# Two routed feed-forward layers after agent attention: the second layer's down projection with the tokens as stationary operand

## The chip, the cores and the metric

The kernel runs on one core of one Trainium2 chip. The metric is the device time of one execution in microseconds; the median of 3 runs of the kernel before is 1658.73 us (1657.83 to 1666.64). Times in the profile are microseconds of one profiled execution.

## The reference

Three layers follow one another, on 22,912 tokens of 128 numbers (2 batches of 11,456), all in float32.

```python
def _attn_ref(q, k, v, agents):            # 49 agents, D = 128
    a2k = sm(agents, k)                    # softmax over 11456 keys
    agent_v = a2k @ v
    q2a = sm(q, agents)                    # softmax over 49 agents
    return q2a @ agent_v

def _moe2_ref(x, w_gate, w1, w2):          # E = 8 experts, F = 1024
    logits = x @ w_gate
    expert_idx = np.argmax(logits, axis=1)
    gate_w = softmax(logits)[chosen]
    for e in range(E):
        mask = expert_idx == e
        h = np.maximum(x[mask] @ w1[e], 0.0)      # up projection, 128 -> 1024
        out[mask] = gate_w[mask, None] * (h @ w2[e])   # down projection, 1024 -> 128
```

The first feed-forward layer is the same but for its gate, which takes the cosine between token and expert embeddings divided by tau. The output of the second one is the output of the kernel.

## The kernel before, in words

The kernel is written engine by engine: each engine has its own program, its order is the order of the code, and semaphores couple the programs. There is no scheduler. It has three attention passes (k, v, q; up to about 455 us) and then two feed-forward stages, called m = 0 and m = 1 in the code.

Tokens are routed by writing: the attention's last pass, and the first feed-forward stage, scatter each token's row (128 numbers, its gate factor and its token number) by an indirect DMA of GpSimd (`scatter`, L491) into a table in HBM in which each expert has its region. A feed-forward stage reads this table in groups of G = 512 rows of one expert. There are at least SURE = 44 groups and at most 52 in a stage; here each stage runs 46. All weights lie in SBUF as a high and a low fp16 part, and activations are split likewise into a high part (ScalarE) and a low part (VectorE), so each product is made of three fp16 products.

One group s, by engine:

- SP: `load_group` (L398 to L400) reads the group's rows into `xin`, of which there are two. It waits for `f.meta`, which VectorE raises when it no longer needs the buffer.
- TensorE: `x_transposes` (L1326), four fp32 transposes of x; `up` (L1346 to L1348), eight chunks of 128 hidden units, three products of 512 columns each; `down` (L1356 to L1358), eight chunks, the weights stationary and 512 tokens streamed, all added up in bank 4. `body` weaves them: the down products of chunks 6 and 7 are made in the next group's body. `post` (L1335) transposes the sums, which come out as columns of tokens, back to rows; in the first stage four gate products (L1338) and the ranks (L1268 to L1272) follow.
- ScalarE: ReLU and high part `hh` (L673), `x_high` (L645), `y_copy` (L650: the sums from PSUM to `yT`), `post_rows` (L663: scales the rows by the gate factor and puts them where the scatter reads them), and in the first stage squares, exponentials and, in the first 32 groups, the high part of the second stage's weights.
- VectorE: low part `hl` (L1128), `x_low` (L1059), the routing arithmetic of the first stage (`post_3` to `post_7`), the token numbers as indices (L1109), `meta_copy` (L1063 to L1068: gate factors and token numbers of the group, from `xin` to `meta`), and in the first 32 groups of the first stage absmax, scale and low part of the second stage's weights (L735, L751).
- GpSimd: four scatters per group, then a wait until they landed (L511), which raises `free`; in the first 32 groups of the first stage also the loads of the second stage's weights.

PSUM banks 0 to 3 are used in turn by the up chunks, 4 by the down sums, 5 by the x transposes, 6 by the output transposes, 7 by gate and ranks. A chunk's bank is written again four chunks later; the wait for `hlo` in `down` is also what makes that safe.

## Time and profile before

| what | value |
|---|---|
| median of 3 runs | 1658.73 us |
| profiled execution, its own time | 1663.49 us |
| its span, first to last instruction | 1661.4 us |
| busy: TensorE / VectorE / ScalarE / GpSimd | 88% / 66% / 57% / 35% |
| chain that ended last | PE 26%, VectorE 25%, DMA 18% (of it arena<-sorted 15%), issue 16% |
| an up or down product of 512 columns, 736 of each line | 379 to 381 ns from start to modelled end |
| a ReLU of ScalarE (L673) | 601 ns |
| a low part of VectorE (L1128) | 688 ns |
| DMA over the span | 72 GB/s |

Products of TensorE overlap: their shown length is longer than the distance between two starts. So the work of TensorE is read from distances between starts, and the period of a stage from the distances between the starts of an instruction that occurs once per group. `arena` is the memory in which `xin`, `xh`, `xl`, `hh`, `hl`, `yT` and the rows to be scattered lie; `ps` is PSUM; `sorted` is the table in HBM; `posi` holds the scatter's indices.

### The profile page before, as it was taken

To read this page: it belongs to the slowest core of one execution; us is meant where nothing else is said; L and a number is where in the kernel's file an instruction comes from. 1 tells how busy PE (TensorE), PEld (TensorE's weight loads), DVE (VectorE), ACT (ScalarE), POOL (GpSimd) and SP (SyncE) were. 2 spreads that over 40 slices of the span, in tenths; PEclk is the share of its full clock that TensorE was granted. 3 is DMA by queue.
4 is the path that set the end of the run, shared out by engine and by line. 5 is a ranking of instruction groups with operands and counts; after the bars stand their busy time and mean duration, and the time that the engine had idled before them with its cause. 6 is when DMAs were issued, how large, how long until landed. Compare 5 with 4: busy or idle time off the path is not lost.

```text
span 1661.4 us, 36575 instructions
## 1 busy us (share of the span) xinstructions
PE 1469.1 (88%) x8056; PEld 873.2 (53%) x8057; DVE 1092.7 (66%) x4578; ACT 949.6 (57%) x2624; POOL 584.5 (35%) x653
## 2 busy tenths in 40 slices
PE   5877799988499999999999999779999999999995
PEld 4875688878244445444444555434444444444442
DVE  2665499999667777777777676645555555555553
ACT  2643377777356666666666666535555555556553
POOL 2011167777623333333332233213232333333332
PEclk7878776676699999999999999989999999999998
DMA  4657533332311212121211111121111111111111
GB/s 124 184 164 221 167 98 100 108 99 74 109 33 52 64 51 68 56 66 49 64 51 39 38 48 42 40 74 50 40 51 38 51 38 48 40 49 42 47 50 30
DMA packets 76378, 118.54 MB, mean 71 GB/s; under 512 B 13999, under 2 KB 37785, under 8 KB 76329
## 3 DMA queue, kind: packets, MB, share of 16 engines
q1 hardware_dynamic: 52649, 63.22, 14.5%
q0 software_dynamic: 22528, 52.65, 10.1%
q10 hardware_dynamic: 1152, 2.13, 0.4%
q8 instruction: 17, 0.28, 0.1%
q14 instruction: 32, 0.26, 0.1%
HBM read 77.59 MB, written 41.54 MB: 72 GB/s over the span
## 4 chain that ended last, share of the span: by engine, by line
PE 26%; DVE 25%; DMA 18%; issue 16%; ACT 7%; DVEq 3%; SPq 3%; POOL 1%; ACTq 1%; POOLq 0%
DMA arena<-sorted 15%; PE ps L1326 4%; ACT arena L673 3%; PE ps L1348 3%; PE ps L1346 3%; PE ps L1347 3%; PE ps L1356 3%; PE ps L1358 3%; PE ps L1357 3%; DVE arena L1128 3%; SPq L398 3%; PE ps L1218 3%; DVEq L1063 2%; ACT arena L663 2%; DMA wst<-in_moe_w 2%
## 5 line engine op out<-in xcount | busy, mean ns | idle before, releaser
L1128 DVE SCALAR_TENSOR_TENSOR arena<-ps,arena 128x512 f16<-128x512 f32 x736 | 496.9, 688 | 336.4 <-ACT arena L673 332.5
L673 ACT ACTIVATE arena<-ps 128x512 f16<-128x512 f32 x736 | 442.1, 601 | 409.8 <-PE ps L1348 400.7
L491 POOL DMA_INDIRECT sorted<-arena,posi x368 | 359.3, 976 | 491.4 <-DVE posi L912 361.1
L491 POOL DMA_INDIRECT out<-arena,posi x188 | 182.6, 971 | 384.4 <-ACT arena L663 324.9
L1356 PE MATMUL ps<-arena,W 128*128 128x512 f16 x736 | 278.9, 379 | 13.7 <-DVE arena L1128 11.3
L1346 PE MATMUL ps<-arena,W 128*128 128x512 f16 x736 | 280.7, 381 | 7.3 <-issue 4.3
L1348 PE MATMUL ps<-arena,W 128*128 128x512 f16 x736 | 280.7, 381 | 0.0
L1347 PE MATMUL ps<-arena,W 128*128 128x512 f16 x736 | 280.6, 381 | 0.0
L1358 PE MATMUL ps<-arena,W 128*128 128x512 f16 x736 | 278.9, 379 | 0.0
L1357 PE MATMUL ps<-arena,W 128*128 128x512 f16 x736 | 278.9, 379 | 0.0
L1218 PE MATMUL ps<-agT,kT 128*128 128x98 f32 x720 | 125.2, 332 | 17.6 <-ACT kT L558 17.3
L1218 PEld LDWEIGHTS ps<-agT,kT 128*128 128x128 f32 x720 | 118.3, 248 | 21.2 <-ACT kT L558 19.4
L1356 PEld LDWEIGHTS ps<-arena,W 128*128 x736 | 75.7, 103 | 85.5 <-issue 22.5
L1346 PEld LDWEIGHTS ps<-arena,W 128*128 x736 | 72.2, 98 | 92.2 <-issue 12.2
L1348 PEld LDWEIGHTS ps<-arena,W 128*128 x736 | 72.3, 98 | 88.1 <-issue 2.1
L591 ACT ACTIVATE arena<-ps 128x128 f32<-128x128 f32 x368 | 95.9, 273 | 37.5 <-PE ps L1338 30.9
L1358 PEld LDWEIGHTS ps<-arena,W 128*128 x736 | 71.9, 98 | 84.9
L1347 PEld LDWEIGHTS ps<-arena,W 128*128 x736 | 72.3, 98 | 81.4 <-issue 1.6
L1326 PE MATMUL ps<-ident,arena 128*128 128x128 f32 x376 | 62.3, 289 | 56.3 <-DMA arena<-sorted 56.0
L663 ACT ACTIVATE arena<-ps,t 128x128 f32<-128x128 f32 x376 | 107.0, 375 | 4.5 <-POOLq L511 4.5
L1357 PEld LDWEIGHTS ps<-arena,W 128*128 x736 | 71.9, 98 | 65.2
L1326 PEld LDWEIGHTS ps<-ident,arena 128*128 128x128 f32 x376 | 40.6, 143 | 101.0 <-DMA arena<-sorted 80.2
(196 smaller groups left out, 2076.1 us busy)
## 6 DMA issues: line engine op xcount, KB each, us to landing
arena<-sorted SPq DMA_DIRECT2D x96, 260.0 KB, 2.7
wst<-in_moe_w POOLq DMA_DIRECT2D x32, 512.0 KB, 4.7
kring<-in_k SPq DMA_DIRECT2D x44, 256.0 KB, 3.0
vring<-in_v SPq DMA_DIRECT2D x44, 256.0 KB, 3.5
kring<-in_q SPq DMA_DIRECT2D x44, 256.0 KB
sorted<-arena,posi POOLq DMA_INDIRECT x368
out<-arena,posi POOLq DMA_INDIRECT x188, 2.3
sorted<-padrow SPq DMA_DIRECT2D x9, 260.0 KB, 3.6
```

The source lines that it names most:

```text
L491: pool.indirect_dma_start(target, bass.IndirectOffsetOnAxis(ap=posi[0:n, slot, c:c + 1], axis=0), rows[slot][0:n, c, 0:width], None, bound ...
L663: last = act.activation(rows[0][:, c, 0:D], ps[:, 6, c * D:(c + 1) * D], ACT.Copy, scale=scale)
L673: act.activation(hh[c], ps[:, c % 4, :], ACT.Relu).then_inc(f.hhi, 1)
L1128: STT(hl[c], ps[:, c % 4, :], 0.0, hh[c], ALU.max, ALU.subtract).then_inc(f.hlo, 1)
L1218: last = mm(ps[:, bank, c * B * A:(c + 1) * B * A], kT[:, u.slot2, c * P:(c + 1) * P], agT[:, :, :].rearrange("p b a -> p (b a)"), start=T ...
L1326: last = tr(ps[:, 5, c * P:(c + 1) * P], xin[slot][:, c, 0:D], ident[:, :])
L1346: mm(out, wh, xh[j], start=True, stop=False)
L1347: mm(out, wh, xl[j], start=False, stop=False)
L1348: mm(out, wl, xh[j], start=False, stop=True).then_inc(f.hps, 1)
L1356: mm(out, wh, hh[c], start=c == 0, stop=False, skip_group_check=True)
L1357: mm(out, wl, hh[c], start=False, stop=False, skip_group_check=True)
L1358: last = mm(out, wh, hl[c], start=False, stop=c == FCH - 1, skip_group_check=True)
```

## The change

Four parts, all in the feed-forward stages.

1. In the second stage `down` makes, per chunk, four blocks of 128 tokens, and for each three products: the tokens' hidden values (128 x 128) are the stationary operand and 128 columns of weights are streamed. The sums come out as rows of tokens in bank 4; `post`, `y_copy` and `yT` are not used in this stage. `post_rows` reads bank 4 and moves from the seventh chunk to the second, the index copy from the seventh chunk to the fourth. The down products of chunks 0 and 1 move behind the up products of chunk 4.
2. Gate factors and token numbers go through a second small buffer, `meta_next`. It is filled for the group ahead (`meta_fetch`), and copied to `meta` a group later (`meta_shift`). `f.meta`, on which SP's loads wait, is raised by the fetch.
3. The second stage's weights are staged (in the first stage's first 32 groups) under one set of semaphores, with the two buffers used in turn; VectorE's absmax and low part are split in halves of 512 columns; the low part's halves stand behind chunks 5 and 6.
4. The loop over the first 32 groups is unrolled by two instead of by four on ScalarE and VectorE.

```diff
+            def next_reduce(i):
+                wait_apart(pool, (FF[1].wam[0], i + 1))
+                pool.partition_all_reduce(wsc[:, 2:3], wsc[:, 0:1], P,
+                                          bass.bass_isa.ReduceOp.max).then_inc(FF[1].war[0], 1)
...
-                        wait_apart(pool, (FF[1].wlo[part // 2], e + 1))
+                        i = e * 2 + part // 2
+                        wait_apart(pool, (FF[1].wlo[0], i * 2 + 2))
                         with pool.If(e < E - 1):
-                            w_load(pool, 1, part // 2, nc.s_assert_within(
+                            wait_apart(pool, (FF[1].wld[0], i * 16 + 32))
+                            next_load(pool, part // 2, nc.s_assert_within(
...
-                        if c == 1:
+                        if c == 1 and m == 0:
                             y_copy(s)
+                        if c == 1 and m == 1:
+                            post_rows(s)
...
-                        if c == 6:
+                        if c == 6 and m == 0:
                             post_rows(s)
...
+            def next_low(i, half):
+                f = FF[1]
+                if half == 0:
+                    dve.wait_ge(f.whi[0], i + 1)
+                STT(next_part(i, 1, half), next_stage(i, half), wsc[:, 4:5], next_part(i, 0, half),
+                    ALU.mult, ALU.subtract).then_inc(f.wlo[0], 1)
...
-                def meta_copy(s, j):
-
-                    e = dve.value_load(tab[0:1, m, 4, bass.ds(s, 1)], min_val=0, max_val=E - 1)
+                def meta_fetch(s, j):
+
+                    e = dve.value_load(tab[0:1, m, 4, bass.ds(s, 1) if not isinstance(s, int) else slice(s, s + 1)],
+                                       min_val=0, max_val=E - 1)
+                    fch(TS(meta_next[:, :, 0], xin[j][:, :, D], cexp[:, m, bass.ds(e, 1)], None, ALU.mult))
+                    dve.tensor_copy(meta_next[:, :, 1], xin[j][:, :, D + 1]).then_inc(f.meta, 1)
+
+                def meta_shift(s):
+
+                    dve.wait_ge(f.meta, s + 2)
                     if m == 1:
                         dve.wait_ge(r.k, s + 1)
                         dve.wait_ge(r.pos, s + 2)
-                    fch(TS(meta[:, :, 0], xin[j][:, :, D], cexp[:, m, bass.ds(e, 1)], None, ALU.mult))
-                    dve.tensor_copy(meta[:, :, 1], xin[j][:, :, D + 1]).then_inc(f.meta, 1)
-
+                    else:
+                        fch.wait()
+                    fch(dve.tensor_copy(meta[:, :, :], meta_next[:, :, :]))
+                    fch.wait()
...
-                        if c == 6 and part in (1, 3):
-                            w_low(1, part // 2, e)
+                        if c in (5, 6) and part == 1:
+                            next_low(e, c - 5)
...
-                        if c == 6:
+                        if c == (6, 3)[m]:
                             post_6(s)
                         if c == 7:
                             post_7(s)
-                            meta_copy(s, j)
+                            meta_shift(s)
+                            meta_fetch(s + 1, 1 - j)
...
+                def rows_down(s, wh, wl, c):
+
+                    if c == 0:
+                        pe.wait_ge(r.rows, s + 1)
+                    pe.wait_ge(f.hlo, s * FCH + (c + 1))
+                    for t in range(4):
+                        out, at = ps[:, 4, t * D:(t + 1) * D], slice(t * P, (t + 1) * P)
+                        mm(out, hh[c][:, at], wh, start=c == 0 and t == 0, stop=False, skip_group_check=True)
+                        mm(out, hh[c][:, at], wl, start=False, stop=False, skip_group_check=True)
+                        last = mm(out, hl[c][:, at], wh, start=False, stop=c == FCH - 1, skip_group_check=True)
+                    if c == FCH - 1:
+                        last.then_inc(r.x, 1)
...
                     post(s)
-                    down(s + 1, ew, 0)
+                    if m == 0:
+                        down(s + 1, ew, 0)
                     x_transposes(s + 1, 1 - j, s * 8 + (16 if j == 0 else 24))
-                    down(s + 1, ew, 1)
+                    if m == 0:
+                        down(s + 1, ew, 1)
                     for c in range(4, FCH):
+                        if m == 1 and c == 4:
+                            pe.wait_ge(f.hlo, (s + 1) * FCH + 1)
                         up(s, j, ew, c)
+                        if m == 1 and c == 4:
+                            down(s + 1, ew, 0)
+                            down(s + 1, ew, 1)
                         down(s + 1, ew, c - 2)
```

How the order of the instructions moves. TensorE, second stage, from the last up product of chunk 3 to the x transposes, before (L1335 the output transposes, L1356 to L1358 a down chunk, L1326 the x transposes):

```order
L1348 MATMUL ps<-arena,W 128x512
L1335 MATMUL ps<-ident,arena 128x128 [waits r2_pos,r2_rows,f1_ysb]
L1335 MATMUL ps<-ident,arena 128x128 x3
L1354 ISA
L1356 ISA [waits f1_hlo]
L1356 MATMUL ps<-arena,W 128x512
L1357 ISA
L1357 MATMUL ps<-arena,W 128x512
L1358 MATMUL ps<-arena,W 128x512
L1324 REGISTER_ALU
L1326 MATMUL ps<-ident,arena 128x128 [waits f1_xin1]
L1326 MATMUL ps<-ident,arena 128x128 x3
```

The same place now (L1421 the last up product, L1397 the x transposes, L1419 to L1421 the up products of chunk 4, L1430 the first down product):

```order
L1421 MATMUL ps<-arena,W 128x512
L1395 REGISTER_ALU
L1397 MATMUL ps<-ident,arena 128x128 [waits f1_xin0]
L1397 MATMUL ps<-ident,arena 128x128 x3
L1472 ISA
L1419 ISA [waits f1_hlo]
L1419 MATMUL ps<-arena,W 128x512
L1420 MATMUL ps<-arena,W 128x512
L1421 ISA
L1421 MATMUL ps<-arena,W 128x512
L1426 REGISTER_ALU
L1430 ISA [waits f1_hlo,r2_rows]
```

The output transposes with their three waits are gone, and the x transposes follow the up products directly; the first down chunk comes behind them and waits for the scaled rows (r2_rows), since it writes the bank that they are read from.

VectorE, first stage, the end of a group, before (L912 the indices, L1063 the expert's number, L1067 and L1068 the meta copy that releases `xin`):

```order
L908 TENSOR_TENSOR arena<-t 128x4 [waits f0_ch]
L912 TENSOR_TENSOR posi<-t 128x4
L1063 ISA
L1063 TENSOR_LOAD tab
L1063 ISA x2
L1067 ISA
L1067 TENSOR_SCALAR meta<-arena,cexp 128x4
L1068 COPY meta<-arena 128x4
```

The same place now (L973 the indices, L1137 the shift, L1124 the expert's number, L1126 and L1127 the fetch for the next group):

```order
L969 TENSOR_TENSOR arena<-t 128x4 [waits f0_ch]
L973 TENSOR_TENSOR posi<-t 128x4
L88 REGISTER_ALU [waits f0_meta]
L1137 COPY meta<-meta_next 128x8 [waits f0_ch]
L88 REGISTER_ALU
L1124 ISA [waits f0_ch]
L1124 TENSOR_LOAD tab
L1124 ISA x2
L1126 ISA
L1126 TENSOR_SCALAR meta_next<-arena,cexp 128x4
L1127 COPY meta_next<-arena 128x4
```

A copy and two waits for VectorE's own instructions are added, and what reads `xin` now reads the group ahead.

ScalarE, second stage, around the row scaling (L673 a ReLU, L663 the scaling), before, where it follows the seventh ReLU of a group:

```order
L673 ACTIVATE arena<-ps 128x512 [waits f1_hps]
L672 REGISTER_ALU
L673 ACTIVATE arena<-ps 128x512 [waits f1_hps]
L663 ACTIVATE arena<-ps,t 128x128 [waits r2_free,r2_k,r2_x]
L663 ACTIVATE arena<-ps,t 128x128 x3
L672 REGISTER_ALU
L673 ACTIVATE arena<-ps 128x512 [waits f1_hps]
```

Now (L705 a ReLU, L694 the scaling), where it follows the second:

```order
L705 ACTIVATE arena<-ps 128x512 [waits f1_hps]
L689 REGISTER_ALU
L694 ACTIVATE arena<-ps,t 128x128 [waits r2_free,r2_k,r2_x]
L694 ACTIVATE arena<-ps,t 128x128 x3
L704 REGISTER_ALU
L705 ACTIVATE arena<-ps 128x512 [waits f1_hps]
L704 REGISTER_ALU
L705 ACTIVATE arena<-ps 128x512 [waits f1_hps]
```

Its waits are the same by name; behind it now stand the ReLUs of chunks 2 and 3.

## Rows read from the trace of the kernel before

**Rows 1.** Busy time per stretch: us, busy per engine (instructions), PEclk, DMA share, GB/s
```profile
467.00:894.00 427.00, 397.64 (x2200) 206.64 (x2198) 331.50 (x1311) 274.16 (x752) 140.55 (x156) 1.00 0.20 56
...
1115.80:1632.00 516.20, 503.51 (x2463) 244.21 (x2464) 291.24 (x570) 298.56 (x616) 169.98 (x176) 1.00 0.16 44
```

**Rows 2.** Instructions of L1326 in three stretches: duration ns min/median/max, first and last start
```profile
L1326 PE MATMUL ps<-ident,arena x128: 272/273/332, 478.4 to 894.3; 128*128 128x128 f32 x128
...
L1326 PE MATMUL ps<-ident,arena x48: 272/273/330, 893.9 to 1036.0; 128*128 128x128 f32 x48
...
L1326 PE MATMUL ps<-ident,arena x180: 272/273/331, 1115.9 to 1633.1; 128*128 128x128 f32 x180
...
  DMA arena<-sorted: 45.6, 86
```

**Rows 3.** Timeline, second stage: start us, us, engine, line, instruction
```profile
1210.25 0.38 PE L1356 MATMUL ps<-arena,W 128*128 128x512 f16 x1
...
1219.96 0.60 PE L1335 MATMUL ps<-ident,arena 128*128 128x128 f32 x4
1220.40 0.38 PE L1356 MATMUL ps<-arena,W 128*128 128x512 f16 x1
...
1210.25 0.10 PEld L1357 LDWEIGHTS ps<-arena,W 128*128 x1
```

**Rows 4.** Chain of waits in the second stage: start us, us, what
```profile
1217.61 0.25 DVE meta L1068
1217.97 0.27 SPq L398
1218.68 2.60 DMA arena<-sorted
1221.33 0.66 PE ps L1326 x4
```

**Rows 5.** Timeline of TensorE, first stage, one group
```profile
700.68 0.38 PE L1348 MATMUL ps<-arena,W 128*128 128x512 f16 x1
701.66 0.39 PE L1356 MATMUL ps<-arena,W 128*128 128x512 f16 x1 [0.60 <-DVE arena L1128]
...
703.61 0.60 PE L1335 MATMUL ps<-ident,arena 128*128 128x128 f32 x4
...
704.86 0.38 PE L1356 MATMUL ps<-arena,W 128*128 128x512 f16 x1
```

**Rows 6.** Timeline of TensorE, first stage, the rank products
```profile
711.49 0.18 PE L1268 MATMUL ps<-oh,upper 128*128 128x32 bf16 x1
...
711.59 0.18 PE L1272 MATMUL ps<-cum,ones 128*128 128x32 bf16 x1
711.62 0.38 PE L1346 MATMUL ps<-arena,W 128*128 128x512 f16 x1
```

**Rows 7.** Timeline of VectorE, first stage, the group before
```profile
695.13 0.69 DVE L1128 SCALAR_TENSOR_TENSOR arena<-ps,arena 128x512 f16<-128x512 f32 x1 [2.07 <-ACT arena L673]
...
698.89 1.28 DVE L751 SCALAR_TENSOR_TENSOR W<-wst,wsc,W 128x1024 f32 x1
...
702.58 0.23 DVE L1067 TENSOR_SCALAR meta<-arena,cexp 128x4 f32<-128x4 f32 x1 [0.64 <-issue]
```

**Rows 8.** Timeline of ScalarE and GpSimd, second stage, and the landing time of scatters
```profile
1203.13 1.14 ACT L663 ACTIVATE arena<-ps,t 128x128 f32<-128x128 f32 x4
...
1209.00 0.97 POOL L491 DMA_INDIRECT out<-arena,posi  x1 [0.30 <-issue]
...
1219.28 0.97 POOL L491 DMA_INDIRECT out<-arena,posi  x1 [1.45 <-issue]
...
out<-arena,posi POOLq DMA_INDIRECT x188, 2.3
```

**Rows 9.** Timeline of TensorE and VectorE at the kernel's end
```profile
1642.24 0.38 PE L1358 MATMUL ps<-arena,W 128*128 128x512 f16 x1
...
1645.99 0.17 DVE L1109 CAST posi<-meta 128x4 int32<-128x4 f32 x1 [2.62 <-POOLq L511]
```

More of the change, by code:

```diff
@@ L310, in w_load, with next_stage, next_part, next_load @@
             eng.dma_start(t if w == 0 else t.rearrange("p (c d) -> p c d", d=D), src).then_inc(FF[m].wld[w], 16)
+        def next_stage(i, half=None):
+            h = F if half is None else F // 2
+            return wst[:, bass.ds((i % 2) * F + (half or 0) * h, h)]
+        def next_part(i, part, half=None):
+            h = F if half is None else F // 2
+            return W[:, bass.ds(i * (2 * F) + (W_M + part * F + (half or 0) * h), h)]
+        def next_load(eng, w, e):
+            src = w_src(1, w)(bass.ds(e, 1) if not isinstance(e, int) else slice(e, e + 1))
+            t = wst[:, w * F:(w + 1) * F]
+            eng.dma_start(t if w == 0 else t.rearrange("p (c d) -> p c d", d=D), src).then_inc(FF[1].wld[0], 16)
         def w_part(m, w, part, eoff):
@@ L688, in _ @@
                 if m == 0:
-                    with act.Fori(0, 4 * E, 4) as s:
-                        for j in range(4):
-                            body(s + j, j % 2, j, s // 4)
+                    with act.Fori(0, 4 * E, 2) as s:
+                        for j in range(2):
+                            body(s + j, j, j, s // 2)
                 with act.Fori(4 * E if m == 0 else 0, SURE, 2) as s:
@@ L1158, in _ @@
                 x_low(0, 0)
+                fch.at, fch.n = None, 1
+                meta_fetch(0, 0)
                 if m == 0:
                     base = ch.n
[L1161 to L1167 removed]
+                    with dve.Fori(0, 4 * E, 2) as s:
+                        i = s // 2
+                        ch.at, ch.n = i * 5 + base, 0
+                        for j in range(2):
+                            body(s + j, j, j, i)
+                        assert ch.n == 5
+                    ch.at, ch.n = None, base + 10 * E
                 with dve.Fori(4 * E if m == 0 else 0, SURE, 2) as s:
@@ L1176, in _ @@
                             body(s + 1, 1)
[L1177 removed]
+                fch.at, fch.n = total * KB + 2, 0
                 fch.wait()
[L1179 removed]
+                dve.wait_ge(f.meta, total + 2)
                 for post in (post_3, post_4, post_6, post_7):
```

82 lines of the change are left out of this document (52 added, 30 removed).

## The prediction

> **What bounds the kernel now.** I read the stages first (granted clock and busy time by stretch), then the start times of one recurring instruction, then who is waited for, then the chain of waits. The two feed-forward stages hold some 1,200 of the 1,661 us, and in their steady parts TensorE is granted its full clock and is busy 93 to 98% of the time [rows 1]. Both work in groups of 512 rows, and each group has exactly one block of four transposes of x (L1326), so the steps between these blocks are the period of the loop. Four records make a block; the last of them starts 0.4 us after the first. In the first stage with weights being prepared there are 31 steps from 478.4 to 893.9, 13.40 us each; without weights 11 steps to 1035.6, 12.88 us; in the second stage 44 steps from 1115.9 to 1632.7, 11.75 us [rows 2].
>
> What of a step is TensorE's own work? From 1210.25 to 1219.96 it starts 45 products of 512 columns without a gap: 0.2158 us each. Transposing the output takes 1219.96 to 1220.40, 0.44; the four x transposes cost the same when they need not wait [rows 3]. A second-stage step therefore holds 48 x 0.2158 + 0.44 + 0.44 = 11.24 us of work, and 0.5 us of waiting for x: the x transposes show idle time released by the DMA in front of nearly every block [rows 2], and the chain says how it arises: VectorE copies the meta columns at the end of its group, only then SP issues the load into the same buffer, the load takes 2.6 us and the transposes start on its landing [rows 4]. In the first stage the gate product and ranks join (703.61 to 704.86 for output transposes and gate, 711.49 to 711.62 for ranks): 10.36 + 1.25 + 0.44 + 0.13 = 12.18 us of work [rows 5, 6]. So both stages are bound by TensorE plus one late load.
>
> **The change part by part.** *Earlier loads.* The meta columns of the next group are read into a second buffer as soon as that group's x_low is done, so the release of an x buffer comes a whole group earlier (in the code, the load of s+2 is issued at the end of body s-1 instead of body s). A load of 2.6 us then has more than 11 us; the DMA wait goes in both stages. I price the added VectorE copy at 0.25, like the meta copy L1068 in the chain [rows 4], and its two waits at some 0.1 each; it hides where VectorE is idle, which is 2.07 us ahead of the fifth chunk of a group [rows 7].
>
> *First stage.* Without weights the step falls to the work of 12.18: 11 x 0.70 = 7.7 us. With weights one stall is left. TensorE's last up product before it starts at 700.68, so ends at 700.90, and the next down product starts at 701.66: 0.76 us for VectorE, which from 695.13 on works without a pause, 6.5 us, through its chunk, the small operations, x_low and the 1.28 us weight operation L751 [rows 5, 7]. The change cuts L751 in two halves and puts one ahead of x_low, but all of it still stands before the same last chunk, so the stall stays, once per two groups. Step (24.36 + 0.76) / 2 = 12.56, and 0.1 on top for VectorE's new copy and the halves' fixed costs (the reduction L735 is likewise halved): 12.65. Saved 31 x 0.75 = 23.3 us. What is late next is VectorE: the DMA wait that goes (0.5 to 0.9 us a group) and some 0.4 us of new work come out of its 2.07 us of idle time, so cover is left but not much.
>
> *Second stage, the products.* 24 products of 512 columns become 96 of 128 with 96 weight loads; the output transposes (0.44) and the copy to yT leave. The streamed columns are the same number, 12,288; the question is the price p of one short product with its own stationary load. Bounds: from below, a quarter of 0.2158 is 0.054. From above, the rank products: five products of 8 to 32 columns, each with a 128x128 stationary load, start from 711.49 to 711.59 and the product after them at 711.62, 0.026 each [rows 6]; if the load were not hidden it would add those 0.026: 0.080. A straight line between 0.026 for 32 columns and 0.2158 for 512 gives 0.064 at 128. I take 0.056, near the lower end: the load for the next product starts together with the running one (L1357's load at 1210.25, the start of L1356's product) [rows 3], and the rank rows show that 0.026 us after such a load begins its product can start; 0.026 fits inside the 0.054 of a 128-column stream. The rank rows also add onto the same bank back to back, as three products per block now do. A step becomes 24 x 0.2158 + 96 x 0.056 + 0.44 = 5.18 + 5.38 + 0.44 = 11.00; saved 44 x 0.75 = 33 us, of which 22 is the wait that goes and 11 the layout itself.
>
> The Trainium skill speaks against this term: TensorE: Matmul & The Clock Gate, section "Back-to-back issue gap", says that in a sustained stream of load and product pairs a product of 128 columns takes about 81 ns. With that figure, an estimate from the page, the second-stage step would be 13.4 us and the whole change slower. The same sentence gives about 131 ns for 512 columns, where this trace has 215.8, so here the measurement disagrees with half of it.
>
> *Second stage, the new ring of waits.* ScalarE now scales the rows at its second chunk, VectorE writes the indices at its fourth, and both wait for the same "free" from the previous scatter. So: scaling 1.14 (1203.13), two more ReLUs of 0.6 each, VectorE's chunk 0.69 and the index cast, about 3.3 us; then GpSimd, whose fourth scatter starts 4.73 us after the scaling ends at 1204.27, and lands in 2.3: 7.0 [rows 8]. 10.3 us in all, against a step of 11.00. It hides with 0.7 us to spare; before, scaling and cast stood side by side and the ring was 1.14 + 7.0 = 8.1.
>
> *Weight staging of the second stage's weights* in the first: one semaphore family in place of two, same order, same two buffers, same two groups per part; the first two loads are now one after the other, in the attention part where GpSimd has no scatter yet. I cost it at nothing; if that cover were missing it would be one landing, some 5 us, once.
>
> *The end.* The last group's scaling waited for the last-but-one scatter: the index cast starts at 1645.99 after 2.62 us of waiting for GpSimd, while TensorE's last product starts at 1642.24 [rows 9]. The earlier indices start that scatter about 4 us sooner in its group, and the yT copy and transposes are gone, so the scaling can start near 1642.6: 3.4 us.
>
> **The sum.** 7.7 + 23.3 + 33 + 3.4 = 67.4 us. With waits of half a microsecond gone, small ones come to light; I allow 0.07 us on each of 86 steps, 6 us. 61 us remain. The profiled execution took 1663.5 us (span 1661.4), so 1602.5; it lies 4.8 us above the median of the runs, 1658.7, which gives 1598.
>
> **Rivals.** (1) The stationary load is not hidden, p = 0.080. For it: no row shows short fp16 products in a long stream, and five rank products may be too few to show what a run of 36 does. Against it: the load's start in [rows 3] and the 0.026 of [rows 6]. It decides from p of about 0.070 on, where 96 x 0.014 x 44 = 59 us eats everything saved; at 0.080 it costs 96 x 0.024 x 44 = 101 us: 1699, slower than before. (2) The second stage gains nothing and stays at 11.7: either p is the straight line's 0.064 (96 x 0.008 x 44 = 34 us), or the ring of waits is over 11 us. For it: one scatter in [rows 8] took 1.45 us longer to issue than its neighbours' 0.30, and the ring has only 0.7 us to spare. Against: that happens rarely, and the ring then recovers. 1598 + 33 = 1631. (3) VectorE becomes the bound of the first stage, so that its loads come early but its step stays: 1598 + 31 = 1629. For it: 6.5 us of unbroken VectorE work from 695.13 and the 0.64 us it sits while it reads the expert number before L1067, which stays and moves behind another wait [rows 7]. Against: 2.07 us of idle time.
>
> **How the numbers follow.** Forecast 0.72, rival 1 0.11, rival 2 0.11, rival 3 0.06. A measurement of this kernel tells about 0.5% (8 us) from no change. Faster: 0.86, from the forecast and rivals 2 and 3, less 0.03 for mixtures of rival 2 with part of rival 1 that end near zero, which is "same"; slower 0.11. Range: below, p = 0.054 (8 us) and no allowance (6 us), so 1584; above it takes in rivals 2 and 3 with some spread, 1640. Rival 1 is left out.
>
> **What will show it.** Steps between blocks of x transposes: 12.65 (first stage with weights), 12.2 (without), 11.0 (second). No idle time from the DMA before them. Twelve products of a block starting 0.056 apart; 0.080 there is rival 1. Idle time of the row scaling before GpSimd's release in every group, and a step equal to the ring, is rival 2. Down products waiting for VectorE in both kinds of groups of the first stage is rival 3. The forecast fails if the step of the second stage is above 11.3 or that of the first with weights above 13.

## The result and the profile after

The changed kernel takes 1592.55 us (median of 4 runs, 1591.48 to 1595.62) against 1659.81 us for the kernel before, measured beside it: a ratio of 0.959 with an interval of 0.956 to 0.962, or 67.3 us less. Predicted were 1598 us, with a range of 1584 to 1640. The profiled execution took 1593.15 us, 70.3 us less than the profiled one of before.

From the page of the changed kernel: the span, TensorE's row, the granted clock in 40 slices, the shares of the chain, and two of the costliest groups (out<-in xcount | busy us, mean ns of one | idle time ahead of them and who ended it).

```profile
span 1591.5 us, 43322 instructions
...
PE 1422.9 (89%) x11180; PEld 978.6 (61%) x11181; DVE 1090.4 (69%) x4722; ACT 918.0 (58%) x2577; POOL 585.9 (37%) x653
...
PEclk7888888886689999999999999969999999999998
...
PE 65%; DVE 19%; issue 8%; DMA 3%; ACT 2%; POOL 1%; DVEq 1%; SPq 0%; ACTq 0%; POOLq 0%
...
L1419 PE MATMUL ps<-arena,W 128*128 128x512 f16 x736 | 281.0, 382 | 8.3 <-issue 4.2
...
L1430 PE MATMUL ps<-W,arena 128*128 x1472 | 260.8, 219 | 4.1 <-ACT arena L694 2.1
```

The chain of waits tells the change best: DMA holds 3% of it where it held 18%, and TensorE 65% where it held 26%. TensorE's share of busy time went from 88 to 89% only; it does less work in less time, so that figure hides what happened. L1430 is one of the three lines of the new short products.

The same three stretches by busy time, clock and DMA as in [rows 1], placed where those stages now lie:

```profile
core 0: us, PE busy (x) PEld busy (x) DVE busy (x) ACT busy (x) POOL busy (x), PEclk, DMA share, GB/s
478.00:878.00 400.00, 390.93 (x2191) 206.65 (x2190) 335.19 (x1377) 270.86 (x745) 140.70 (x156) 1.00 0.22 60
...
1090.00:1540.00 450.00, 447.88 (x5062) 333.41 (x5061) 260.54 (x570) 249.51 (x528) 159.63 (x164) 1.00 0.16 48
```

In the second stage TensorE is now busy for 447.88 of 450 us at its full clock: nothing but its own work is left; of the 2.1 us that are missing nearly all is the one wait told of below, under the indices at the second chunk.

The x transposes (L1397, before L1326) were the place of the wait in [rows 2]. All of them in the two stages from 473.8 us on:

```profile
L1397 PE MATMUL ps<-ident,arena x368: 272/273/447, 473.8 to 1566.0; 128*128 128x128 f32 x184
its engine sat idle before it (us, times) until:
  issue: 8.6, 3
  DMA arena<-sorted: 7.7, 1
```

The 45.6 us in 86 waits for the DMA of [rows 2] have gone but for one of 7.7 us. That one is the first block of the second stage, which waits for the first stage to end and is no part of a loop. The steps between blocks, from the starts of these transposes:

| part | step before | predicted | step after |
|---|---|---|---|
| first stage with weights, 31 steps | 13.40 | 12.65 | 12.17 and 13.08 in turn, mean 12.64 |
| first stage without, 11 steps | 12.88 | 12.18 | 12.17 |
| second stage, 44 steps | 11.75 | 11.00 | 10.98; once 13.51; the last two 12.49 and 11.21 |

The question on which the change hung was the price of a short product. TensorE in the second stage, three up products of 512 columns and then short ones (start us, duration, line):

```profile
1142.10 0.38 PE L1421 MATMUL ps<-arena,W 128*128 128x512 f16 x1
1142.32 0.22 PE L1430 MATMUL ps<-W,arena 128*128 x1
1142.37 0.22 PE L1431 MATMUL ps<-W,arena 128*128 x1
1142.43 0.22 PE L1432 MATMUL ps<-W,arena 128*128 x1
1142.48 0.22 PE L1430 MATMUL ps<-W,arena 128*128 x1
...
1142.93 0.22 PE L1432 MATMUL ps<-W,arena 128*128 x1
1142.99 0.38 PE L1419 MATMUL ps<-arena,W 128*128 128x512 f16 x1
```

Read the starts, not the durations: each row lasts 0.22 us, yet twelve of them take 1142.32 to 1142.99, so 0.056 us apiece, each with a stationary block of its own. A step is then 24 x 0.2158 + 96 x 0.056 + 0.44 = 10.99 us, and the trace has 10.98.

**Where the 70.3 us are.** By the starts of the blocks, the span of the profiled execution shrank by 69.9 us:

| part of the span | us less | predicted |
|---|---|---|
| up to the first block of the first stage | 3.7 | 0 |
| two steps from there to the start of the 31 | 0.9 | not priced |
| first stage with weights, 31 steps | 23.8 | 23.3 |
| first stage without, 11 steps | 7.8 | 7.7 |
| the stage's exit and the change to the second stage | 1.3 | not priced |
| second stage, 44 steps | 29.6 | 33 |
| from the last block to the end | 2.9 | 3.4 |

The first row is mostly not the change's. The first block starts at 455.42 us in the trace of before and at 451.75 in that of after, but a second execution of the same changed kernel has it at 453.90, and the experiments below, which leave the attention passes as they are, spread it over 447.3 to 454.1. From 200 to 300 us, in the attention passes, the granted clock was 0.70 in the trace of before, 0.84 in that of after and 0.71 in the second execution. The execution of before was also a long one, 3.7 us over its median, where that of after is 0.6 us over its own. Without these 3.7 us the traces differ by 66.2 us, and the medians by 67.3.

The 29.6 us of the second stage fall short of the 33 although its step is 10.98 where 11.00 was worked out: the step of 13.51 cost 2.5 us, and the last two 1.7.

### The profile page after: what moved, and what is told of

Its sections match the earlier page's. It is cut to its first block, busy times and chain, and to the rows that moved or that the text cites. A ratio compares the mean times of both kernels' runs of the same rounds, so it can differ in the third digit from the quotient of the medians.

```text
span 1591.5 us, 43322 instructions
## 1 busy us (share of the span) xinstructions
PE 1422.9 (89%) x11180; PEld 978.6 (61%) x11181; DVE 1090.4 (69%) x4722; ACT 918.0 (58%) x2577; POOL 585.9 (37%) x653
## 3 DMA queue, kind: packets, MB, share of 16 engines
q1 hardware_dynamic: 52649, 63.22, 15.2%
q0 software_dynamic: 22528, 52.65, 10.6%
## 4 chain that ended last, share of the span: by engine, by line
PE 65%; DVE 19%; issue 8%; DMA 3%; ACT 2%; POOL 1%; DVEq 1%; SPq 0%; ACTq 0%; POOLq 0%
PE ps L1419 9%; PE ps L1421 9%; PE ps L1420 9%; PE ps L1430 5%; PE ps L1431 5%; PE ps L1432 5%; PE ps L1445 4%; PE ps L1447 4%; PE ps L1446 4%; PE ps L1397 3%; PE ps L1286 3%; PE ps L1411 2%; DMA wst<-in_moe_w 2%; DVE arena L1197 1%; PE ps L1408 1%
## 5 line engine op out<-in xcount | busy, mean ns | idle before, releaser
L1197 DVE SCALAR_TENSOR_TENSOR arena<-ps,arena 128x512 f16<-128x512 f32 x736 | 493.3, 686 | 233.8 <-ACT arena L705 221.5
L705 ACT ACTIVATE arena<-ps 128x512 f16<-128x512 f32 x736 | 434.3, 603 | 361.5 <-PE ps L1421 356.0
L1419 PE MATMUL ps<-arena,W 128*128 128x512 f16 x736 | 281.0, 382 | 8.3 <-issue 4.2
L1421 PE MATMUL ps<-arena,W 128*128 128x512 f16 x736 | 280.9, 382 | 0.0
L1420 PE MATMUL ps<-arena,W 128*128 128x512 f16 x736 | 280.9, 382 | 0.0
L1430 PE MATMUL ps<-W,arena 128*128 x1472 | 260.8, 219 | 4.1 <-ACT arena L694 2.1
L1432 PE MATMUL ps<-W,arena 128*128 x1472 | 260.8, 219 | 0.0
L1431 PE MATMUL ps<-W,arena 128*128 x1472 | 260.7, 219 | 0.0
L1430 PEld LDWEIGHTS ps<-W,arena 128*128 128x128 f16 x1472 | 144.0, 98 | 37.0 <-issue 4.8
L1431 PEld LDWEIGHTS ps<-W,arena 128*128 128x128 f16 x1472 | 144.0, 98 | 32.3
L1445 PE MATMUL ps<-arena,W 128*128 128x512 f16 x368 | 139.4, 379 | 10.3 <-DVE arena L1197 7.9
L1432 PEld LDWEIGHTS ps<-W,arena 128*128 128x128 f16 x1472 | 144.0, 98 | 0.0
L1447 PE MATMUL ps<-arena,W 128*128 128x512 f16 x368 | 139.5, 379 | 0.0
L1446 PE MATMUL ps<-arena,W 128*128 128x512 f16 x368 | 139.4, 379 | 0.0
L1286 PE MATMUL ps<-agT,kT 128*128 128x98 f32 x720 | 119.4, 321 | 20.8 <-ACT kT L588 19.5
L1286 PEld LDWEIGHTS ps<-agT,kT 128*128 128x128 f32 x720 | 112.6, 238 | 24.5 <-ACT kT L588 21.6
L1421 PEld LDWEIGHTS ps<-arena,W 128*128 x736 | 72.4, 98 | 88.2 <-issue 2.2
L694 ACT ACTIVATE arena<-ps,t 128x128 f32<-128x128 f32 x376 | 107.2, 372 | 24.0 <-DVE t L1143 18.5
L1419 PEld LDWEIGHTS ps<-arena,W 128*128 x736 | 72.2, 98 | 60.8 <-issue 20.1
```

Of the source, the lines that this page charges most:

```text
L705: act.activation(hh[c], ps[:, c % 4, :], ACT.Relu).then_inc(f.hhi, 1)
L1197: STT(hl[c], ps[:, c % 4, :], 0.0, hh[c], ALU.max, ALU.subtract).then_inc(f.hlo, 1)
L1286: last = mm(ps[:, bank, c * B * A:(c + 1) * B * A], kT[:, u.slot2, c * P:(c + 1) * P], agT[:, :, :].rearrange("p b a -> p (b a)"), start=T ...
L1419: mm(out, wh, xh[j], start=True, stop=False)
L1420: mm(out, wh, xl[j], start=False, stop=False)
L1421: mm(out, wl, xh[j], start=False, stop=True).then_inc(f.hps, 1)
```

## The experiments

Two theories stood against each other for the gain. One: it is the wait for the load, twice 0.5 to 0.9 us in a pair of steps, and the layout of the down products gives the smaller part (11 of 33 us in the second stage). Two: the layout gives most, since it takes transposes and a copy out of the second stage. The first two experiments each leave one of the two out.

**The load of a group issued one group later, as before.** All else of the change stays.

```diff
                 def body(s, j):
-                    sp.wait_ge(f.meta, s + (j + 2))
+                    sp.wait_ge(f.meta, s + (j + 3))
                     load_group(s + (j + 2), j)
```

> The changed kernel with SP's load of group s+2 held back until the fetch of group s+1, as late as in the kernel before (part 2 of the change undone in its effect on the loads). Theory: the early load is what lets the new product layout pay at all. In the second stage the load then starts after the shift and fetch at the end of a group, and the x transposes stand right behind the up products, with no output transposes and no down chunk ahead of them: the path from the last up product to the landed load is about 6.5 us, TensorE has 4.8 us of work on the way, so it waits 1.7 us a group and the step is 12.65 us, more than the 11.75 of the kernel before. First stage: 12.9 without weights, 13.5 with. Sum about 1592 + 75 + 45 = 1712. Rival: the wait is as long as in the kernel before (0.5 us a group): second stage 11.5, sum about 1640.

Measured: 1749.28 us (one run; 1712 expected), more than 150 us above the changed kernel and about 90 above the one before. Who is waited for in its second stage (us in total, times, longest):

```profile
POOL out L514 <- DVE posi L1178: 321.8, 41, 8.5
...
PE ps L1397 <- DMA arena<-sorted: 63.8, 41, 1.9
```

In the second stage the step is 12.77 us on the mean, near the 12.65 worked out, and it has its DMA wait of some 1.6 us in each of 41 steps. That is longer than the 0.5 us of before, as the expectation had it: the output transposes and a down chunk no longer stand ahead of the x transposes, so TensorE reaches these sooner. So the new layout with the late load makes the second stage slower than before (12.77 against 11.75). In the first stage the expectation missed: steps of mostly 13.5 us without weights and of 14.6 on the mean with them, 0.6 and 1.1 above it. The landing takes 3.5 and 3.1 us in the two groups from 1021 us on, where the trace of before has 2.6 and 2.7 in the same part of the stage, and from the start of VectorE's seventh chunk to the load's issue 3.9 us pass (1017.21 to 1021.11) where before there were 3.5. Both explain a part; why the landing became slower was not tried.

**The second stage's down products as before, with the early load.** The changed kernel with the weights stationary again, the transposes and the copy to `yT` put back.

```diff
-                        if c == (6, 3)[m]:
+                        if c == 6:
...
-                    if m == 1:
-                        rows_down(s, wh, wl, c)
-                        return
...
-                    if m == 0:
-                        down(s + 1, ew, 0)
+                    down(s + 1, ew, 0)
```

> The changed kernel with the second stage's down projection, output transposes, copy and row scaling as in the kernel before (part 1 undone), early loads and weight staging kept. Theory: the early loads alone bring the second stage from 11.75 to its TensorE work of 11.24 us, so this kernel lies 44 x 0.26 = 11.5 us above the changed one, plus up to 3 us at the end: 1604 to 1607. First stage as in the changed kernel, 12.17 and 13.08. Rival: the layout is worth more than its TensorE work (it also shortens the chain through ScalarE): step 11.5 or more, 1615 or above.

Measured: 1604.07 us (1601.53 to 1606.54), ratio to before 0.966 [0.963, 0.969]. The step of the second stage is 11.23 us: the 11.24 us of work that the prediction had read out of [rows 3] before anything was run, without the wait. The first stage is as in the changed kernel. So parts 2 to 4 of the change are worth about 56 us, and the layout 11.5 us on top of them: of the 29.6 us of the second stage 20.7 come from the load and 8.9 from the layout. No run takes the load and the new staging of the weights (parts 3 and 4) apart. The staging runs only in the first 32 groups of the first stage, though, so the gains of the steps behind them are the load's, and in the 31 steps of those groups the trace of before shows the wait itself. Waits of TensorE between 478 and 878 us, kernel before:

```profile
PE ps L1326 <- DMA arena<-sorted: 18.8, 30, 1.1
```

That is most of the 23.8 us saved there; how much the staging adds to it is not shown. Theory one stands. Nor do the two add up when looked at from the other side: the layout with the late load costs, the layout with the early one gains.

**Indices written at the seventh chunk, as before.** This lengthens the ring scaling, indices, scatter, landing, free, scaling.

```diff
-                        if c == (6, 3)[m]:
+                        if c == 6:
```

> The changed kernel with the second stage's index copy back behind the seventh chunk instead of the fourth, nothing else. Theory of the ring of waits: free -> row scaling -> (TensorE's down chunks 0 to 2, up 5, down 3, up 6) -> ReLU and low part of chunk 6 -> index copy -> four scatters and landing -> free. 1.14 + 4.1 + 0.76 + 0.75 + 0.2 + 7.0 + 0.1 = 14.05 us against TensorE's 10.98, so the step of the second stage becomes about 14 us and the kernel 1592 + 44 x 3.07 = 1727. Rival: the scatter is far off the critical path (GpSimd is busy 37%), nothing changes: 1592.

Measured: 1778.29 us (one run). Waits, and the row of busy time and granted clock, of its second stage:

```profile
ACT arena L694 <- POOLq L534: 168.9, 42, 6.7
...
PE ps L1430 <- ACT arena L694: 121.3, 42, 5.6
...
1100.00:1740.00 640.00, 516.57 (x5240) 375.45 (x5239) 269.48 (x591) 256.51 (x548) 163.18 (x168) 0.93 0.12 35
```

This is what it looks like when the ring bounds the loop: the row scaling (L694) waits for GpSimd in all 42 groups, and TensorE for the scaling. The shorter steps, 17 of 44, are 14.1 to 14.4 us, close to the 14.05 worked out. But they are mixed with longer ones, most of 15.2 to 15.8, and the mean is 15.13; that part missed, by about 1.1 us a step or some 48 us in the sum. In the stretch the granted clock is 0.93 where the changed kernel has 1.00 in its own row above. TensorE, which stands idle for about 2.9 us of each step here, is granted the lower level, 1.2 GHz, for a part of the time, and its products then take longer. How much of the 48 us is the clock was not separated.

**The same changed kernel again.** The kernels of the experiments ran in three sets, each on one chip and beside runs of the kernel before. This one ran in the second set, with the kernels of 64 and 32 columns and the one of the early low part below.

> The changed kernel itself, for comparison with the others of this call: 1592, steps 12.17 and 13.08 in the first stage, 10.98 in the second.

Measured: 1595.13 us (1592.06 to 1597.06), ratio 0.960 [0.958, 0.963]; the same result. A difference of some 2 us between kernels of different sets tells nothing.

**What is the alternate step of 13.08?** The first stage's steps alternate between 12.17, which is all work, and 13.08. In a group of the second kind TensorE and VectorE in the changed kernel (L1197 is VectorE's chunk, L796 one half of the weights' low part, L1445 the first down product):

```profile
656.73 0.38 PE L1447 MATMUL ps<-arena,W 128*128 128x512 f16 x1
657.18 0.39 PE L1419 MATMUL ps<-arena,W 128*128 128x512 f16 x1
...
659.79 0.39 PE L1445 MATMUL ps<-arena,W 128*128 128x512 f16 x1 [0.50 <-DVE arena L1197]
...
655.70 0.74 DVE L796 SCALAR_TENSOR_TENSOR W<-wst,wsc,W  x1
...
657.56 0.74 DVE L796 SCALAR_TENSOR_TENSOR W<-wst,wsc,W  x1
...
658.97 0.68 DVE L1197 SCALAR_TENSOR_TENSOR arena<-ps,arena 128x512 f16<-128x512 f32 x1
```

Products of 512 columns start 0.216 apart; 656.73 to 657.18 is 0.23 us more, a wait for x_low, which the first half of L796 pushed back. From 658.91, the last up product, to 659.79 there are 0.66 us more, the wait for the chunk that starts at 658.97, which both halves pushed back. Together 0.9 us. Two kernels test it: both halves behind x_low, and both ahead of the group's late work.

Both halves behind x_low:

```diff
-                        if c in (5, 6) and part == 1:
-                            next_low(e, c - 5)
+                        if c == 6 and part == 1:
+                            next_low(e, 0)
+                            next_low(e, 1)
```

> The changed kernel with both halves of the weights' low part behind the seventh chunk, none ahead of x_low. Theory: the stall of 0.91 us every second group of the first stage is the sum of VectorE's work between the fifth chunk's ReLU and the last low part, whatever its order: steps stay 12.17 and 13.08, 1592. Rival: splitting and moving one half forward was worth something: step 13.4 or more instead of 13.08, 5 us or more above 1592.

Measured: 1592.78 us (1590.84 to 1596.59), ratio 0.960 [0.956, 0.963]; the steps are 12.17 and 13.08 again. The wait for x_low has gone and the one for the chunk has grown by as much (the profile gives it 0.7 us in each of 16 groups where it gave 0.5). Where the halves stand among VectorE's last chunks does not matter: the same work is ahead of the same chunk.

Both halves at the fourth chunk, behind the first routing operations, where VectorE has idle time; ScalarE's high part is made before its squares for that:

```diff
                         if c == 3:
-                            post_square(s)
                             if part == 1:
                                 next_high(e)
+                            post_square(s)
...
-                        if c in (5, 6) and part == 1:
-                            next_low(e, c - 5)
...
+                        if c == 3 and part == 1:
+                            next_low(e, 0)
+                            next_low(e, 1)
```

> The changed kernel with the second stage's weights prepared earlier in the group: ScalarE makes the high part ahead of its squares, VectorE both halves of the low part ahead of the fifth chunk, where it is idle for 1.24 us. Theory: the stall of 0.91 us at the second down product of the next group comes from VectorE's unbroken work behind the fifth chunk, 6.5 us; with 1.3 us taken out of it the stall goes and every step with weights is TensorE's 12.17: 16 x 0.91 = 14.6 us less, 1578. Rival: the idle time is shorter than the work put into it and the squares come 0.5 us later, so part of the stall comes back at the fifth chunk: steps of 12.4 to 12.8 every second group, 1582 to 1588.

Measured: 1578.07 us (1577.33 to 1578.99), ratio 0.951 [0.949, 0.952]. It is faster than both kernels: 17 us less than the changed one of its own set, 14.5 less than the changed one's first runs; 16 stalls of 0.91 us would be 14.6. The waits of TensorE in the stretch 478 to 878 us, first of the changed kernel, then of this one:

```profile
PE ps L1445 <- DVE arena L1197: 7.9, 16, 0.5
```

```profile
PE ps L1420 <- issue: 0.3, 1, 0.3
```

All sixteen are gone, and of the first stage's 31 and 11 steps all but one (12.68) are 12.17. That is 14.0 us; another 2.1 us, from the last of these steps to the first of the second stage, was not foreseen and not followed. So VectorE's total work never bounded this stage; the order of its work did.

**Indices at the second chunk.** The kernel of the last experiment, with the ring of the second stage made shorter.

```diff
-                        if c == (6, 3)[m]:
+                        if c == (6, 1)[m]:
```

> The kernel with the early low part (1578.1), and the second stage's index copy behind the second chunk instead of the fourth. Theory of the ring: it gets shorter by two ReLUs and a low part, from 10.3 to about 9.0 us, so steps stay 10.98, and only the one group in which GpSimd's second scatter starts 3.08 us late costs less (step 13.49 before, about 12.2 now): 1 to 1.5 us less, which three rounds hardly tell. Rival: VectorE waits for the free buffer earlier in the group and holds up its low parts: steps above 11.0.

It is meant for the one step of 13.51 us. What happened there in the changed kernel, GpSimd and then TensorE:

```profile
1378.11 0.97 POOL L514 DMA_INDIRECT out<-arena,posi  x1 [6.55 <-DVE posi L1178]
1382.16 0.97 POOL L514 DMA_INDIRECT out<-arena,posi  x1 [3.08 <-issue]
1383.44 0.97 POOL L514 DMA_INDIRECT out<-arena,posi  x1 [0.30 <-issue]
...
1389.09 0.23 PE L1430 MATMUL ps<-W,arena 128*128 x1 [2.07 <-ACT arena L694]
```

The second scatter of a group was issued 3.08 us late instead of 0.30. The next scaling waits for that group's scatters, and the short products, which write into the bank that the scaling reads, wait for the scaling. The group's last scatter also took 2.93 us to land where nearly all others took 2.25, so the buffer came free 3.5 us late. In nearly all other groups it comes free 0.6 or 1.4 us ahead of the scaling, by turns; what the ring could not take up is the 2.5. Measured with the earlier indices: 1575.69 us (1572.73 to 1577.53; the kernel before had 1654.79 in that set), ratio 0.952 [0.949, 0.956], not to be told from the 0.951 of the kernel without this edit. The trace is clearer than the time. The same late scatter is there:

```profile
1363.68 0.97 POOL L514 DMA_INDIRECT out<-arena,posi  x1 [3.08 <-issue]
```

and no step is longer than 11.07 us but the last two (12.48 and 11.21). So the mechanism is shown. The expectation had the late group still cost something, a step of 12.2; it costs nothing, and the 44 steps take 2.4 us less. That is below what the runs resolve.

**How short may the products be?** Two kernels cut each short product into pieces, the same columns in all, to see when the stationary load begins to show.

The first of the three products, its last arguments left out:

```diff
-                        mm(out, hh[c][:, at], wh, ...)
+                        for k in range(2):
+                            kk = slice(k * 64, (k + 1) * 64)
+                            mm(out[:, kk], hh[c][:, at], wh[:, kk], ...)
```

> The changed kernel with each short product cut in two of 64 columns, each with its own stationary load: 192 per group, same columns in sum. Theory (load hidden under the running product, product = columns / 2.4 GHz + 2.4 ns): 0.029 us each, second stage 5.18 + 5.58 + 0.44 = 11.2, 10 us more: 1602. Rival (the load of 0.026 is not wholly hidden once the stream is nearly as short): up to 0.053 each, step 15.8, about 1800.

Measured with 64 columns: 1629.1 us (one run). The products start 0.029 us apart, half of 0.056, so the load is still hidden. Yet the steps are 11.59 and 11.76, and the reason is another:

```profile
1154.72 0.19 PE L1435 MATMUL ps<-W,arena 128*128 x1
1155.14 0.39 PE L1419 MATMUL ps<-arena,W 128*128 128x512 f16 x1 [0.23 <-issue]
...
PE ps L1419 <- issue: 9.3, 42, 0.4
```

About 0.4 us pass between a short product and the up product behind it, once in each of 42 groups. At this place the engine's program reads the next group's address into a register (at 1154.37); at that moment 13 products of 0.029 are still to come, 0.35 us of cover, and the next wide product starts 0.77 us after the read does. In the changed kernel the read starts 0.87 us ahead of the wide product (1146.51 to 1147.38), and short products fill all of it. Moving that read ahead tests it:

```diff
+                    if ahead is not None:
+                        nxt = ahead()
                     for c in range(4, FCH):
...
-                        if c == 4 and ahead is not None:
-                            nxt = ahead()
```

> The kernel with products of 64 columns, but TensorE's load of the next group's expert column (a register load of its sequencer) stands ahead of the fifth up chunk instead of behind down chunk 2. Theory: the 64-column kernel's step was 11.6 to 11.8 instead of 11.2 because its block of short products ran out (0.35 us behind the start of that register load, which with what follows takes 0.85) before the sequencer had the next wide product ready: a gap of 0.4 us there in each group. Products of 64 columns themselves start 0.029 apart. With the register load where wide products cover it, the step is 11.2 and the kernel 1629 - 44 x 0.45 = 1609. Rival: the gap belongs to the change from short to wide products and stays: 1629.

Measured: 1613.28 us (one run), steps of 11.22 and 11.37. The 42 waits have become one:

```profile
PE ps L1419 <- issue: 0.7, 1, 0.7
```

The step fell by 0.38 us on the mean, 17 us in 44 steps; the 44 steps as they are took 13.6 us less, since two of them were longer than before. (The two times are of different sets; the kernel before had 1660.18 in the first and 1654.79 in this one, so that 1629.1 and 1613.28 stand to it as 0.981 and 0.975.) The 11.22 is the 11.2 worked out, since 192 products of 0.029 take a little longer than 96 of 0.056; the 0.15 more of every other step was not followed.

With 32 columns:

> The same with four products of 32 columns: 384 per group. Theory: now the load sets the pace, 0.026 us as between the rank products: 384 x 0.026 = 10.0, step 15.6, 1592 + 203 = 1795. Rival: a long stream of instructions can't be handed to TensorE that fast, or the loop's code, some 105 KB by then, is loaded anew in each trip: step above 18, over 1900, with more than 21 instruction packets of 16 KB in the second case.

Measured: 2015.98 us (one run). The theory's 1795 missed and the rival's "over 1900" came true. Within a block the products start 0.025 us apart, as foreseen from the 0.026 of [rows 6], though 32 columns alone, as an estimate from the 0.2158 of 512, would take 0.014. Something that each product or its load costs is no longer hidden; the runs do not tell whether it is the load itself. Products and transposes then come to 15.2 us a step, and the shorter steps are 17.2 to 17.9: the 2 us between lie among the short products, with several gaps of 0.1 us and one of 0.5 ahead of a wide product. Every other step is about 23 us. TensorE around such a place, the busy time and granted clock around it, and the queue that carries instructions:

```profile
1450.19 0.38 PE L1421 MATMUL ps<-arena,W 128*128 128x512 f16 x1
1455.12 0.39 PE L1419 MATMUL ps<-arena,W 128*128 128x512 f16 x1 [3.26 <-issue]
1455.34 0.55 PE L1420 MATMUL ps<-arena,W 128*128 128x512 f16 x1
...
1440.00:1451.00 11.00, 10.68 (x275) 8.80 (x273) 4.03 (x7) 3.30 (x7) 3.89 (x4) 1.00 0.09 27
...
1456.00:1469.00 13.00, 11.64 (x258) 8.91 (x256) 3.56 (x7) 4.61 (x10) 2.92 (x3) 0.76 0.05 15
...
q8 instruction: 219, 3.59, 0.8%
```

TensorE stands for 3.26 us with no one to wait for, once per trip of the loop, and is then granted a clock of 0.76 on average for 13 us, that is, the lower level for about half of them. The last row gives the answer, the second case of the rival: 219 packets and 3.59 MB of instructions, where the changed kernel has 21 and 0.34 MB, and the 64-column kernel 26 and 0.43. The loop's code is fetched anew on every trip: 198 packets more in 22 trips, nine a trip. From 1443.7 us on, in the 41 us of one trip, nine of these packets start, one of them at 1452.33, inside the stop; in the 64-column kernel there is none between 1111 and 1586 us. Counted in the trace, a trip of the loop is some 1,840 TensorE instructions with 32 columns and some 1,010 with 64, where nothing is fetched again.

The Trainium skill, Runtime: NRT & Kernel Launch, section "Instruction fetch mechanics", says that a taken branch to a target outside the current window of two pages forces a fetch before the engine goes on, and puts TensorE's memory for instructions at 128 KiB, in blocks of 16 KiB or 256 instructions. As an estimate by that page, 1,840 instructions are 7.2 blocks, and with a loop that starts inside a block and a block fetched ahead nine, one more than there is room for; 1,010 are four. With the 128 KiB as the limit the trace agrees, by its nine packets a trip. With a window of two pages it does not: the loop of 1,010 is about four pages long and was not fetched again. No run had a loop of a size between.

## Why the prediction was right, and where it was not

**Earlier loads.** Right. The wait is gone in both stages, and with the layout of the second stage put back what is left, this part and the new staging, is worth some 56 us. In the second stage and in the first without weights, where there is no staging, the steps fall to the work worked out.

**First stage without weights.** 12.18 worked out, 12.17 measured. A sum of work read from starts in one trace held to a hundredth, because nothing but TensorE was left.

**First stage with weights.** 12.65 against 12.64, but out of a stall of 0.91 us where the sum took 0.76 and 0.2 for two steps of new work. The place was right (VectorE's low part ahead of the chunk of which the down product makes use); the prediction did not see that the half put ahead of x_low would hold up an up product as well, 0.23 us of the 0.9. It also left the gain unseen that lay beside it: the stall can be moved away altogether, for some 15 us.

**Price of a short product.** 0.056 taken, 0.056 measured; so rival 1 (0.080) fell, and with it the straight line of 0.064. What settled it beforehand was the row where a stationary load starts together with the running product [rows 3], and the rank products [rows 6]: their 0.026 is the shortest pace of such a pair, as the 0.025 of the 32-column kernel shows, and both lie well inside 0.056. The rule cited in the prediction, about 81 ns in a sustained stream (the Trainium skill, TensorE: Matmul & The Clock Gate, section "Back-to-back issue gap"), is not borne out: 1,472 products of each of three lines ran at 56 ns. The same section has a formula for a single product, a 2.4th of a nanosecond per column and 2.5 on top, 55.8 ns at 128 columns and 215.8 at 512, and both agree with this trace's streams.

**Ring of waits.** 10.3 us worked out, and it hid in a step of 10.98, but for one group. In the trace a scaling that starts at 1362.86 is followed by a free buffer at 1372.86: 10.0 us. Rival 2 was right in its mechanism and wrong in its frequency: the rare late scatter does break through once, for 2.5 us, which the prediction had put down as something from which the ring recovers. With the indices later, the shorter steps (14.1 to 14.4 us for 14.05) bear the ring's size out, and the mean of 15.13 does not.

**VectorE as the bound** (rival 3). It did not come. Its idle time ahead of the fifth chunk went from about 2 us (2.07 in the group of [rows 7]) to 1.24 us in groups with the low part, so cover was left.

**The end.** 3.4 us worked out, 2.9 measured from the last block of transposes. The scaling now starts at 1576.94, when the last short product (1576.28) is done, as said; but from the last block to that product there are 10.6 us where there were 9.5, since the token-row products of the last chunks all stand at the tail.

**The allowance.** This is the step that was off. The sum of the terms was 67.4 us; the medians differ by 67.3. The prediction then took 6 us off, 0.07 for each of 86 steps, for small waits that would come to light. In that form they did not come: two of the three kinds of steps run at their work to a hundredth, and the 0.23 us ahead of an up product lie inside the third's 12.64. What came were single waits, 2.5 us once and 1.7 in the last two steps. By the traces the priced terms gave 64.1 us for 67.4, so they fell short by 3.3 of the 6 us, and places without a price gave 2.2. The 5.5 us by which 1598 lies above the measured 1592.55 are thus an allowance that stood on no row, and of which half was used and most of that made up elsewhere. That the medians differ by the sum of the terms, within 0.1 us, is luck: in the second execution's set they differ by 65.

## What to carry to other kernels

Where an engine's loop has a wait in every step, work out its own work from the starts of its instructions; with the wait taken away the step fell here to that sum. An allowance on every step is due only where a row shows the next wait; price the single late events that the rows show instead. A change of layout that shortens the bound engine's work also shortens the cover of every transfer and every ring beside it, so price it together with the loads: here it was worth 11.5 us with the early load, and with the late one the step was 1 us longer than before the change. Look for idle time of the second engine before deciding it is too busy: the same operations, moved a few chunks forward, gave 14 to 17 us.

## What the hardware did that was not expected

- A TensorE loop of some 1,840 instructions was fetched anew on each trip: 219 instruction packets, a stop of 3.3 us, and a lower granted clock behind it, some 6 us a trip in all (steps of 23 for 17). One of some 1,010 was not (26 packets).
- A register read in TensorE's own program was free here only while enough work stood queued: with 0.35 us of short products it showed as 0.4 us, with 0.87 us it did not. The read itself lasts 0.31 us, and with the register work behind it the next wide product starts 0.77 us after it.
- In all twelve traces, before and after and of the experiments, the second scatters of the same two groups of the second stage, the tenth and the twenty-ninth, are issued late by the same amounts, 1.45 and 3.08 us instead of 0.30 (3.21 in the 32-column kernel). In the kernel before they cost nothing, as its ring of 8.1 us had more than 3 us to spare in a step of 11.75. Their cause stays open.
